# Layer 2's narrow group of tokens: last or first

### Which function is being tuned?

```python
x = attn_out.transpose(0, 2, 1, 3).reshape(4608, 512)
h = x @ w_in                                   # layer 1
x = (h * np.tanh(np.log1p(np.exp(h)))) @ w_out
h = x @ w2_in                                  # layer 2
return (h - np.tanh(h)) @ w2_out
```

### What does the change do?

The narrow group becomes group 0, with tokens 0 to 511; the wide groups follow. `width(q)` gives its width, and a new function `first2(q)` its first token, used in the load of x and in the store of the results. The load of the first x waits for as many layer 1 tiles as 512 tokens need (2, before 4).

```diff
         def width(q):
-            return TN if q < NQ - 1 else TN // 2
+            return TN if q > 0 else TN // 2
+
+        def first2(q):
+            return (2 * q - 1) * TN if q > 0 else 0
...
         # store_y2
-                    row, first = (2 * a + i - 1) * P, q * 2 * TN + (j - 1) * n
+                    row, first = (2 * a + i - 1) * P, first2(q) + (j - 1) * n
...
         # load_x
-                    sp.wait_ge(y1_stored, 16 * KC * -(-2 * TN // HT))
+                    sp.wait_ge(y1_stored, 16 * KC * -(-TN // HT))
...
-                    first = q * 2 * TN + (j - 1) * n
+                    first = first2(q) + (j - 1) * n
```

### What does the profiler show before the change?

The page is one execution under the profiler, slowest core; times in us unless marked ns, Lnnn a source line. Parts: engine busy times, 40 slices in busy tenths (PEclk is TensorE's granted clock), DMA queues, the critical chain, the costliest instruction groups (busy, mean ns, idle before and its releaser), DMA issues.

```text
span 1408.6 us, 25549 instructions
## 1 busy us (share of the span) xinstructions
PE 1390.1 (99%) x9668; PEld 1226.1 (87%) x9668; DVE 783.4 (56%) x1189; ACT 732.0 (52%) x1372; POOL 132.9 (9%) x182
## 2 busy tenths in 40 slices
PE   5999999999999999999999999999999999999999
PEld 3899989899898998999988888888888888888899
DVE  5643352543525335363436596668855795668566
ACT  4656465664656656564544445444545454444453
POOL 0001321212222222222000000000000000000000
PEclk9999999999999999999999999999999999999999
DMA  7844654666546565333156777767776877677899
GB/s 268 293 155 154 195 195 136 222 190 214 197 142 236 155 219 182 119 135 122 48 176 194 253 209 235 198 206 255 219 212 193 264 212 225 194 223 208 273 376 326
DMA packets 194233, 289.79 MB, mean 206 GB/s; under 512 B 43840, under 2 KB 71232, under 8 KB 194112
## 3 DMA queue, kind: packets, MB, share of 16 engines
q1 hardware_dynamic: 194112, 288.16, 64.5%
HBM read 236.32 MB, written 51.77 MB: 205 GB/s over the span
## 4 chain that ended last, share of the span: by engine, by line
PE 97%; DMA 1%; DVE 1%; ACT 1%; issue 0%; SPq 0%; ACTq 0%; DVEq 0%
PE y_ps L760 9%; PE y_ps L758 9%; PE y_ps L759 9%; PE y_ps L809 9%; PE y_ps L810 9%; PE y_ps L808 9%; PE h_ps L808 7%; PE h_ps L810 7%; PE h_ps L809 7%; PE h_ps L741 6%; PE h_ps L743 5%; PE h_ps L742 5%; PE at_ps L664 2%; PE at_ps L622 1%; PE at_ps L600 1%; PE at_ps L644 1%
## 5 line engine op out<-in xcount | busy, mean ns | idle before, releaser
L1211 DVE TENSOR_TENSOR g_lo<-g_all,g_hi 128x288 fp32r<-128x288 f32 x256 | 122.2, 477 | 342.5 <-ACT g_hi L924 341.2
L758 PE MATMUL y_ps<-g_hi,w_out_hi 128*128 128x288 f32 x1024 | 302.0, 295 | 0.0
L760 PE MATMUL y_ps<-g_hi,w_out_lo 128*128 128x288 f32 x1024 | 301.6, 294 | 0.0
L759 PE MATMUL y_ps<-g_lo,w_out_hi 128*128 128x288 f32 x1024 | 301.4, 294 | 0.0
L918 ACT ACTIVATE g_all<-h_ps 128x288 f32<-128x288 f32 x256 | 105.9, 414 | 242.5 <-PE h_ps L743 241.7
L759 PEld LDWEIGHTS y_ps<-g_lo,w_out_hi 128*128 128x128 f32 x1024 | 192.1, 188 | 0.0
L758 PEld LDWEIGHTS y_ps<-g_hi,w_out_hi 128*128 128x128 f32 x1024 | 192.1, 188 | 0.0
L760 PEld LDWEIGHTS y_ps<-g_hi,w_out_lo 128*128 128x128 f32 x1024 | 192.1, 188 | 0.0
L741 PE MATMUL h_ps<-a_hi,up_hi 128*128 128x288 f32 x512 | 158.5, 310 | 5.2 <-DVE a_lo L1173 5.2
L743 PE MATMUL h_ps<-a_hi,up_lo 128*128 128x288 f32 x512 | 151.4, 296 | 0.0
L742 PE MATMUL h_ps<-a_lo,up_hi 128*128 128x288 f32 x512 | 151.2, 295 | 0.0
(11 more groups left out here) (132 smaller groups left out, 2635.4 us busy)
## 6 DMA issues: line engine op xcount, KB each, us to landing
w_ring<-w_products SPq DMA_DIRECT2D x560, 256.0 KB, 3.0
w_in_raw<-in_moe_w_in SPq DMA_DIRECT2D x32, 1024.0 KB, 5.3
w_products<-w_new SPq DMA_DIRECT2D x112, 256.0 KB, 2.2
v_nat<-in_v SPq DMA_DIRECT2D x16, 640.0 KB, 5.7
kT<-in_k SPq DMA_DIRECT2D x16, 576.0 KB, 4.9
qT<-in_q SPq DMA_DIRECT2D x16, 576.0 KB, 5.7
x_layer<-y_sb SPq DMA_DIRECT2D x64, 144.0 KB, 3.4
w_raw<-in_moe_w_out SPq DMA_DIRECT2D x16, 512.0 KB, 4.1
```

The costliest lines, as they stand in the source:

```text
L758: nc.tensor.matmul(y_ps[j][:, 0:HT], w_out_hi[:, c, js], gh, start=c == 0, stop=False)
L759: nc.tensor.matmul(y_ps[j][:, 0:HT], w_out_hi[:, c, js], gl, start=False, stop=False)
L760: last = nc.tensor.matmul(y_ps[j][:, 0:HT], w_out_lo[:, c, js], gh, start=False, stop=c == FC - 1)
L1211: nc.vector.tensor_tensor(g_lo1[:, n % 4, :], g_all1[:, n % 2, :], g_hi1[:, n % 4, :].bitcast(F32), ALU.subtract).then_inc(g_lo_ready, 1)
```

### How fast was the old version?

| | before |
|---|---|
| time, median of 3 runs | 1412.57 us (1412.26 to 1412.85) |
| time of the profiled execution | 1410.57 us |
| its span | 1408.6 us |
| TensorE busy | 1390.1 us (99%) |
| VectorE busy | 783.4 us (56%) |
| ScalarE busy | 732.0 us (52%) |
| GpSimd busy | 132.9 us (9%) |
| moved by DMA | 289.79 MB, 206 GB/s on average |
| waits of TensorE from 640 us to the end | 0.5 us for VectorE, 0.3 us for a weight piece |

### What was predicted before the run?

TensorE was taken to bound the kernel before and after, busy throughout layer 2. Load 2.8, preparation 2.0, end 0.5 and start 0.4 us sum to 5.7 us, or 1418.3 us; predicted 1418 us, range 1413.5 to 1423.

### What happened to the run time?

Slower: a run takes 0.68% more time than it did.

| | before | after |
|---|---|---|
| median, same chip | 1412.85 us (1412.26 to 1417.66, 5 runs) | 1422.6 us (1421.01 to 1423.77, 5 runs) |
| ratio to before | | 1.0068, 95% interval 1.0056 to 1.0079 |
| profiled execution, its span | 1410.57 us, 1408.6 us | 1423.77 us, 1421.6 us |

A forecast was written before the change was run, and what follows sets the result against it.

The forecast's parts named there:

- TensorE's own work does not change: All of layer 2: matmuls stay the same in number and width, so the move itself costs TensorE nothing.
- The load of x makes TensorE wait 2.8 us: Beside the narrow group: loading 2.1 MB takes 5.5 us, 2.7 us of ring lead remain, TensorE waits 2.8 us.
- Preparing the wide x on VectorE costs 2.0 us: Narrow group's down unit: VectorE has 7.6 us of work per 5.7 us product, 1.9 us excess twice, second covered; 2.0 us taken.
- The end costs 0.5 us, the start 0.4 us: Last copy and store of 512 columns, not 256: 0.5 us; last layer 1 store beside narrow pieces: 0.4 us.
- The other side, 1412.4 us: Layer 2: spare transfer rate and g ring lead absorb the costs, only the end's 0.5 us stays; within 0.2% given 23%.

### Why was the prediction right in direction and range, and where it was too low?

The main cause of the 9.75 us is the load of the next group's x, 2.1 MB, which now falls beside the narrow group, where the weights alone draw 370 GB/s. Without that load the kernel was only 2.7 us slower than before, so the load is worth 7.1 us: 5.0 us in which TensorE waited for a weight piece (from 766.2 to 771.3 us), and 1.9 us because it then ran on at a granted clock of 0.50 for 4 us.

The prediction was 1418 us with a range of 1413.5 to 1423; 1422.6 us were measured, near its upper edge. It put the slowdown at 5.7 us, and 9.75 us were measured. Two terms fell short, both in the same direction, and the total stayed inside only because the range was wide. Point by point:

- **TensorE's own work does not change.** Right: 443 matmuls in 100 us in a wide group and 169 in 20 us in the narrow one, before and after.
- **The load of x makes TensorE wait 2.8 us.** Right in mechanism, mis-sized: 5.0 us. The sum took 5.5 us for 2.1 MB at 379 GB/s, 5.7 us of lead in the ring of weight pieces, and 3.0 us for a piece to land. The 3.0 us are the median over the whole kernel, 560 pieces of which 448 belong to wide groups. With the DMA engines full a piece took 4.8 us (4.7 us in the narrow group of the kernel before, where it could have been read). Then the lead that is left is 0.9 us, not 2.7, and 5.5 - 0.9 = 4.6 us. Read directly it was less still: the last piece ahead of the load landed 0.4 us before TensorE began it, and the load put 5.4 us between two landings, so 5.4 - 0.4 = 5.0 us. With half the load ahead of time the wait was 2.6 us, with none it was gone; with the same bytes in four portions apart from each other the waits added up to 5.15 us.
- **Nothing was set down for the clock.** Missing, 1.9 us: a wait of 5 us was followed by 4 us at the lower level, 1.2 GHz (granted clock 0.50). The Trainium skill, "TensorE: Matmul & The Clock Gate", section "HAM oscillation — how this bites in real kernels", tells of a kernel whose waits for transfers leave the next stretch of work at half rate; the trace agrees, with 0.50 behind this wait. With the waits cut into five of at most 1.8 us the clock stayed at 1.00.
- **Preparing the wide x on VectorE costs 2.0 us.** Right in size, 2.1 us, but made up otherwise. One excess of 1.9 us was expected to show whole and a second to be covered by the two wide pieces between; two waits were found, 1.03 us ahead of these pieces and 1.04 us behind them, so each excess showed in part. Nor was the first of them VectorE's alone: a rounding of 1.05 us on ScalarE stood in its chain, and VectorE was idle for 0.57 us of it. That the sum fits is in part luck. With half of the preparation done earlier, and no load beside it, both waits went; the whole gain of that was smaller, 1.6 us in the trace and 1.0 us by the medians, whose intervals overlap.
- **The end costs 0.5 us, the start 0.4 us.** The end 0.6 us. At the start 1.1 us, and between 0.3 and 1.5 us in the variants that begin with the narrow group; but with that group in the middle 0.3 and 0.7 us were lost at its beginning too, so this is no price of the neighbourhood of layer 1 alone, as the prediction had it. Which transfer it is was not tested.
- **The other side, 1412.4 us: the DMA engines have more than 379 GB/s to give, and VectorE's excess is worked off in a lead.** They reached 404 GB/s in one window of 2 us, but with 370 GB/s taken by weights that leaves 34 GB/s or less, 60 us for 2.1 MB. The narrow group's second part, the down unit, beside which the load stands, has about 40 us. VectorE's excess was not worked off either: 2.1 us of it showed.

With 4.6 us in place of 2.8 and 1.9 us for the clock, the prediction's own sum would have come to 5.7 + 1.8 + 1.9 = 9.4 us, 0.35 us off the measured difference. This is reckoned after the fact, and it comes so near also because smaller misses cancel: 0.4 us more of the long wait, 0.45 us of a second wait for a piece and 0.7 us more at the start, against 0.44 us of a wait that went and the 1 us by which the traces lie further apart than the medians.

The order in which the transfers were served fits what the Trainium skill states in "DMA: Bandwidth & Descriptors", section "Queues, rings and completion order": each engine takes the descriptors of a ring in their order. Here weights and x go out on one queue, and the trace agrees: the last of the four loads of x had landed at 770.6 us, and the weight piece issued right behind it landed at 771.3 us.

### What carries over to other kernels?

A group that runs at the limit of the transfers is best placed where nothing has to be fetched for a successor, here at the end; ask of every reordering whose loads the tight stretch will then have to carry. Take the time to landing from the stretch in question and not from the median of the kernel, since the lead of a ring of prefetched pieces is what remains after it; better still, read how long before its use the last piece landed. Where bytes beyond the limit can't be avoided, several short waits cost about the same waiting as a long one (5.15 us against 5.4 us here). The long one cost the clock as well, and so, in one run, did a wait of 0.4 us followed by one of 2.5 us; five waits of at most 1.8 us did not.

### What did the runs show of the hardware?

- The lower clock came behind one wait of 5 us in two kernels: 0.50 for about 4 us and 1.9 us lost with the narrow group first, 2.7 us and 1.4 us lost with it in the middle. Behind a single wait of 2.6 us it did not come; behind a wait of 0.4 us and then one of 2.5 us it did (0.54 and 0.61 in the next two rows of 2 us). Each of these is one profiled execution. Five waits of 0.6 to 1.8 us, spread over 18 us, left it at 1.00.
- A piece of 256 KB took 2.9 us to land at about 220 GB/s and 4.7 to 5.0 us (medians) at 350 to 400 GB/s, on the same queue. This holds the waiting behind what was issued before it: right behind the 2.1 MB of x it was 7.9 us.
- The load of x was not slowed more than the weights: 7.1 us to landing for 0.5 MB beside the narrow group, 6.1 us beside wide ones; a weight piece 4.8 us against 2.9 us.
